# One scan over four head groups, a full-width state update and the low part of x on GpSimd in a gated recurrence ahead of two expert layers

### What is the reference?

```python
def _attn_ref(q, k, v, alpha) -> np.ndarray:
    B, H, S, D = q.shape
    state = np.zeros((B, H, D, D), dtype=np.float32)
    y = np.zeros_like(q)
    for t in range(S):
        state = alpha[:, :, t, :, None] * state + np.einsum('bhd,bhe->bhde', k[:, :, t], v[:, :, t])
        y[:, :, t] = np.einsum('bhd,bhde->bhe', q[:, :, t], state)
    return y.astype(np.float32)
...
    x = np.ascontiguousarray(attn_out.transpose(0, 2, 1, 3)).reshape(B * S, H * D)
    x = _moe_ref(x=x, **moe_kwargs)
    return _moe2_ref(x=x, **moe2_kwargs)
```

### What does the change do?

- In memory alpha, q and k stand in this order, and each group's row of 128 columns gets one column of zeros ahead of it: 129 columns (GP).
- One scan over all four groups replaces four. Where it meets a group's column of alpha zero, it multiplies by zero and adds one (first_ones), so it starts again from one. The backward scan does the same with last_inv, which holds the reciprocals in each group's last column; it reads alpha one column ahead.
- q_dec's instruction raises a semaphore of its own, s_qd, and ACT's copy to q_one waits for that one.
- The state is updated at full width: one sum and one product over 128 partitions and 384 columns. The blocks of other heads are multiplied by zero, with totals that POOL makes from a mask (own) and the last column of decay.
- POOL makes x_lo (low_part), one chunk earlier in the order than DVE did. Its split of the weights is now in two steps, after the low parts of the last batch's fourth and fifth iteration.
- v_one and its copies are gone: PE multiplies each head's probs by the 48 columns of v_sb that belong to it.

```diff
-        qka_sb = sb("qka_sb", [P, NB, 3, G, P], stack=inner)
+        qka_sb = sb("qka_sb", [P, NB, 3, G, GP], stack=inner)
...
-            def single_values(b, c):
-                n = c % NB
+            def total_decay(b, c):
+
                 pool.wait_ge(s_dec, b * C + c + 1)
-                pool.wait_ge(s_one, b * C + c + PRIMED)
-                pool.wait_ge(s_vin[n], 16 * (b * (C // NB) + c // NB + 1))
-                pool.sem_inc(s_mark, 1)
-                for r in range(2):
-                    ins = pool.tensor_copy(v_one[:, n, r, :, r * D:(r + 1) * D],
-                                           v_sb[:, n].rearrange("p (g e) -> p g e", g=G)[:, :, r * D:(r + 1) * D])
-                ins.then_inc(s_one, 1)
+                pool.wait_ge(s_st, b * (C - 1) + max(c - 1, 0) + PRIMED)
+                pool.tensor_tensor(totals[:, c % 2], own[:].unsqueeze(1).to_broadcast([P, G, 2 * D]),
+                                   decay[:, c % NB, :, P:GP].to_broadcast([P, G, 2 * D]), ALU.mult).then_inc(s_tot, 1)
+
+            def low_part(i, p):
+
+                pool.wait_ge(s_xc, 2 * i + 2)
+                pool.tensor_tensor(x_lo[:, :, bass.ts(i, P)], xT[:, p].rearrange("p (k t) -> p k t", k=KD),
+                                   x_hi[:, :, bass.ts(i, P)].bitcast(FP32), ALU.subtract).then_inc(s_xs, 1)
+
+            def batch(b, first, last):
+                for c in range(C):
+                    i = b * C + c
+                    if c + 1 < C - 1:
+                        total_decay(b, c + 1)
+                    elif c + 1 == C and not last:
+                        total_decay(b + 1, 0)
+                    if not (first and c == 0):
+                        low_part(i - 1, (c - 1) % 2)
+                    if last and c == C // 2:
+                        split_hi(0, 0, 0, True)
+                    if last and c == C // 2 + 1:
+                        split_lo(0, 0, 0)
...
-                act.wait_ge(s_dec, b * C + c + 1)
+                act.wait_ge(s_qd, b * C + c + 1)
...
-                for g in range(G):
-                    scan = dve.tensor_tensor_scan(decay[:, n, g], qka_sb[:, n, 2, g], zeros[:], 1.0,
-                                                  ALU.mult, ALU.add)
-                steps.link(scan)
...
+                flat = lambda a: a.rearrange("p g t -> p (g t)")
+                steps.link(dve.tensor_tensor_scan(flat(decay[:, n]), flat(qka_sb[:, n, 0]), flat(first_ones[:]), 0.0,
+                                                  ALU.mult, ALU.add))
+                dve.tensor_tensor(q_dec[:, n], qka_sb[:, n, 1, :, 1:GP], decay[:, n, :, 1:GP], ALU.mult).then_inc(s_qd, 1)
+                steps.link(dve.reciprocal(last_inv[:, :, P], decay[:, n, :, P]))
+
+                ahead = qka_sb[:, n].rearrange("p x g t -> p (x g t)")
+                steps.link(dve.tensor_tensor_scan(flat(inv[:])[:, ::-1], ahead[:, G * GP:0:-1],
+                                                  flat(last_inv[:])[:, ::-1], 0.0, ALU.mult, ALU.add))
+                dve.tensor_tensor(k_dec[:, n], qka_sb[:, n, 2, :, 1:GP], inv[:, :, 1:GP], ALU.mult).then_inc(s_dec, 1)
...
                 dve.wait_ge(s_kv, b * (C - 1) + c + 1 + PRIMED)
+                dve.wait_ge(s_tot, b * (C - 1) + c + 1)
...
+                new, kv = state[:, (c + 1) % NB], ps_kv[:, 0:G * 2 * D].rearrange("p (g e) -> p g e", g=G)
+                if c > 0:
+                    steps.link(dve.tensor_tensor(stsum[:], state[:, n], kv, ALU.add))
+                    kv = stsum[:]
+                dve.tensor_tensor(new, kv, totals[:, c % 2], ALU.mult).then_inc(s_st, 1)
...
                     for r in range(2):
-                        mm = pe.matmul(y, probs[:, p, r, g], v_one[:, n, r, g],
-                                       start=(c == 0 and r == 0), stop=(r == 1))
+                        head = slice((2 * g + r) * D, (2 * g + r + 1) * D)
+                        mm = pe.matmul(ps_y[:, head], probs[:, p, r, g], v_sb[:, n, head], start=(c == 0), stop=(c == 0 or r == 1))
...
+    chunks = np.stack([inputs["alpha"], inputs["q"], inputs["k"]]).reshape(3, B, G, 2, C, P, D)
+    qka = np.zeros((B, C, 2, D, 3, G, GP), chunks.dtype)
+    qka[..., 1:GP] = chunks.transpose(1, 4, 3, 6, 0, 2, 5)
```

More of the change, by code:

```diff
@@ L15 @@
 C = S // P
+GP = P + 1
 G = H // 2
@@ L95, in recurrence_and_experts @@
         inner = ExitStack()
-        qka_sb = sb("qka_sb", [P, NB, 3, G, P], stack=inner)
+        qka_sb = sb("qka_sb", [P, NB, 3, G, GP], stack=inner)
         v_sb = sb("v_sb", [P, NB, DM], stack=inner)
-        decay = sb("decay", [P, NB, G, P], stack=inner)
-        inv = sb("inv", [P, G, P], stack=inner)
+        decay = sb("decay", [P, NB, G, GP], stack=inner)
+        inv = sb("inv", [P, G, GP], stack=inner)
+        first_ones = sb("first_ones", [P, G, GP], stack=inner)
+        last_inv = sb("last_inv", [P, G, GP], stack=inner)
         q_dec = sb("q_dec", [P, NB, G, P], stack=inner)
@@ L107, in recurrence_and_experts @@
         state = sb("state", [P, NB, G, 2 * D], stack=inner)
-        stsum = sb("stsum", [P, G, D], stack=inner)
-        zeros = sb("zeros", [P, P], stack=inner)
+        stsum = sb("stsum", [P, G, 2 * D], stack=inner)
+        own = sb("own", [P, 2 * D], stack=inner)
+        totals = sb("totals", [P, 2, G, 2 * D], stack=inner)
         inner.close()
@@ L333, in _ @@
             pool.sem_inc(s_spl, PRIMED)
-            pool.sem_inc(s_one, PRIMED)
             pool.sem_inc(s_free, 2)
             pool.memset(q_one[:], 0.0)
-            pool.memset(v_one[:], 0.0)
-            pool.memset(state[:], 0.0)
+            pool.sem_inc(s_xs, PRIMED)
             pool.memset(zero[:], 0.0)
@@ L381, in split_part, with split_lo @@
                                    ALU.add).then_inc(s_pool, 1)
+            def split_lo(u, half, m):
+                hi, lo = split[half][m]
                 pool.wait_ge(s_pool, 2 * u + m + 2)
@@ L388, in split_unit @@
                     split_part(u, half, m, first)
[L390 to L399, removed]
+            total_decay(0, 0)
+            batch(0, True, False)
+            with pool.Fori(1, B - 1) as b:
+                batch(b, False, False)
+            batch(B - 1, False, True)
+            low_part(B * C - 1, (C - 1) % 2)
             split_part(0, 0, 1, True)
@@ L630, in _ @@
         def _(dve):
-            for primed in (s_st, s_ac, s_xs, s_pr, s_gl):
+            for primed in (s_st, s_ac, s_pr, s_gl):
                 dve.sem_inc(primed, PRIMED)
@@ L636, in _ @@
                 dve.memset(qka_sb[:, n], 1.0).then_inc(s_gap, 1)
-            dve.memset(zeros[:], 0.0).then_inc(s_gap, 1)
+            dve.memset(first_ones[:, :, 0:1], 1.0)
+            dve.memset(first_ones[:, :, 1:GP], 0.0)
+            dve.memset(last_inv[:, :, 0:P], 0.0)
+            dve.memset(own[:], 0.0).then_inc(s_gap, 1)
             dve.wait_ge(s_gap, NB + 1)
+            for r, base in HALVES:
+                dve.memset(own[base:base + D, r * D:(r + 1) * D], 1.0)
             def prepare(b, c):
@@ L676, in update @@
                 dve.wait_ge(s_kv, b * (C - 1) + c + 1 + PRIMED)
+                dve.wait_ge(s_tot, b * (C - 1) + c + 1)
                 if not (isinstance(b, int) and b == 0 and c == 0):
                     dve.wait_ge(s_y, b * C + c - 1 + PRIMED)
[L679 to L686, removed]
-                        steps.link(dve.tensor_tensor(stsum[rows], old, kv, ALU.add))
-                        ins = dve.tensor_tensor(new, stsum[rows], total, ALU.mult)
-                ins.then_inc(s_st, 1)
-            PREPARED, UPDATED = 3, 2
+                new, kv = state[:, (c + 1) % NB], ps_kv[:, 0:G * 2 * D].rearrange("p (g e) -> p g e", g=G)
[3 more added lines that the diff above has]
+                dve.tensor_tensor(new, kv, totals[:, c % 2], ALU.mult).then_inc(s_st, 1)
+            PREPARED, UPDATED = 3, 1
             def batch(b, first, last):
@@ L696, in batch @@
                     i, p = b * C + c, c % 2
-                    if not (first and c < 2):
-                        low_part(i - 2, p)
                     if c < C - 1:
```

25 lines of the change are left out of this document (7 added, 18 removed).

### What does the profiler show before the change?

The page is one execution under the profiler, slowest core; times in us unless marked ns, Lnnn a source line. Parts: engine busy times, 40 slices in busy tenths (PEclk is TensorE's granted clock), DMA queues, the critical chain, the costliest instruction groups (busy, mean ns, idle before and its releaser), DMA issues.

```text
span 2465.3 us, 42182 instructions
## 1 busy us (share of the span) xinstructions
PE 2363.7 (96%) x14791; PEld 2350.0 (95%) x14791; DVE 1110.0 (45%) x2128; ACT 692.1 (28%) x1247; POOL 460.1 (19%) x313
## 2 busy tenths in 40 slices
PE   6989999999999999999999999999993999999998
PEld 6989999999999999999999999999982999999998
DVE  8993355333333333333333333333444566666664
ACT  3442111111111111111111111111441555555554
POOL 2023012020120210202202012021125222232322
PEclk9999999999999999999999999999995999999999
DMA  6453000000000000000000000000322577676765
GB/s 140 104 135 115 0 26 26 0 26 0 26 26 0 26 0 26 26 0 26 26 0 26 0 26 26 0 26 0 65 29 59 183 225 222 224 224 224 224 224 134
DMA packets 49058, 177.92 MB, mean 72 GB/s; under 512 B 15328, under 2 KB 33760, under 8 KB 39040
## 3 DMA queue, kind: packets, MB, share of 16 engines
q1 hardware_dynamic: 34592, 153.04, 19.9%
q0 software_dynamic: 14432, 24.44, 4.4%
HBM read 154.01 MB, written 23.45 MB: 72 GB/s over the span
## 4 chain that ended last, share of the span: by engine, by line
PE 89%; DVE 6%; issue 2%; DMA 1%; ACT 1%; POOL 1%; another core or an unknown queue 1%; DVEq 0%; ACTq 0%; SPq 0%; POOLq 0%
PE bank L1088 43%; PE bank L1079 42%; DVE inv L656 1%; DVE decay L650 1%; PE bank L1196 1%; DVE probs L664 1%; PE bank L1135 1%; PE bank L997 1%; DMA slots<-record,places 1%; POOL slots L415 0%; PE bank L1129 0%; DVE state L688 0%; DVE stsum L687 0%; DVE x_lo L670 0%
## 5 line engine op out<-in xcount | busy, mean ns | idle before, releaser
L1088 PE MATMUL bank<-w_hi,h_hi 128*128 128x384 f32 x2032 | 687.0, 338 | 4.2 <-DVE h_lo L752 4.2
L1088 PE MATMUL bank<-w_lo,h_hi 128*128 128x384 f32 x2032 | 681.7, 335 | 0.0
L1088 PE MATMUL bank<-w_hi,h_lo 128*128 128x384 f32 x2032 | 681.0, 335 | 0.0
L523 ACT ACTIVATE h_hi<-bank 128x384 fp32r<-128x384 f32 x512 | 251.5, 491 | 1322.1 <-PE bank L1079 1304.1
L1079 PE MATMUL bank<-x_hi,w_hi 128*128 (+1 forms) x1536 | 516.8, 336 | 0.0
L1079 PE MATMUL bank<-x_lo,w_hi 128*128 (+1 forms) x1536 | 515.7, 336 | 0.0
L1079 PE MATMUL bank<-x_hi,w_lo 128*128 (+1 forms) x1536 | 515.6, 336 | 0.0
L752 DVE SCALAR_TENSOR_TENSOR h_lo<-bank,h_hi 128x384 fp32r<-128x384 f32 x512 | 284.8, 558 | 385.1 <-ACT h_hi L523 369.5
L763 DVE SCALAR_TENSOR_TENSOR acc<-bank,route,acc 128x384 f32 (+1 forms) x336 | 186.8, 612 | 588.8 <-PE bank L1088 588.8
L1088 PEld LDWEIGHTS bank<-w_hi,h_hi 128*128 128x128 f32 x2032 | 383.1, 189 | 4.7 <-issue 4.7
L1088 PEld LDWEIGHTS bank<-w_lo,h_hi 128*128 128x128 f32 x2032 | 383.1, 189 | 0.0
(11 more groups left out here) (154 smaller groups left out, 1950.5 us busy)
## 6 DMA issues: line engine op xcount, KB each, us to landing
raw<-wts SPq DMA_DIRECT2D x78, 1536.0 KB, 6.2
qka_sb<-qka SPq DMA_DIRECT2D x48, 288.0 KB, 4.7
out_dram<-zrow SPq DMA_DIRECT2D x1, 5376.0 KB, 18.1
v_sb<-v SPq DMA_DIRECT2D x24, 192.0 KB, 2.5
x<-acc SPq DMA_DIRECT2D x8, 576.0 KB
xg<-x,slot_in POOLq DMA_INDIRECT x62, 5.9
out_dram<-ys,slot_out POOLq DMA_INDIRECT x62, 6.9
x<-zrow SPq DMA_DIRECT2D x1, 768.0 KB, 18.6
```

Of the source, the lines that this page charges most:

```text
L523: act.activation(h_hi[:, f], ps_h[f][:, 0:TW], ACT.Relu).then_inc(s_hh, 1)
L1088: mm = pe.matmul(ps_o[s][:, 0:DM], hx, w, start=(first and n == 0), stop=(last and n == 2))
```

### How long did it take before?

| | |
|---|---|
| median of 3 runs | 2464.3 us (2458.3 to 2467.7) |
| the profiled execution | 2467.1 us, its span 2465.3 us |
| busy, share of the span | PE 96%, PEld 95%, DVE 45%, ACT 28%, POOL 19% |
| granted TensorE clock, mean | 0.982 |
| recurrence | from the start to 202.7 us, where the dense part's first products begin |
| chain that ended last, by engine | PE 89%, DVE 6%, others under 3% each |

### What was expected?

DVE was taken to bound the recurrence (43.91 us a batch), TensorE close behind. Savings of 14.5 to the last k_dec, 17.3 with the start, less 0.5 for the tail, gave 16.8, say 16.5: 2448 us, range 2438 to 2462.

### Did it help?

Change in run time: -0.86%.

The changed kernel takes 2440.9 us (median of 4 runs, 2438.6 to 2443.3), the kernel before in the same comparison 2466.0 (4 runs, 2458.3 to 2469.6): a ratio of 0.9914, 95% interval 0.9898 to 0.993, or 25.1 us less. The profiled execution took 2441.35 us, its span 2439.5.

The account below looks back on a forecast made before the run.

Parts of the forecast that it names:

- Scans: DVE's decay and inv scans, each joined from four into one: 1.19 us each, together 0.58 us less per chunk.
- the cheap bound of 0.86: Joined scan on DVE if a column costs 1.08 ns: 0.86 us per scan, the two saving 1.3 us.
- the first rival: TensorE becomes the bound, through scans at the cheap bound or low parts beside the mask: 2441 us, chance 0.22.
- Update: DVE's state update as one sum and one product of 384 columns: 1.10 us for 1.57, so -0.47 per full chunk.
- unhindered chunk of 6.19: A full chunk on DVE without POOL's holds: 6.19 us, from 7.71 less 0.47, 0.47 and 0.58.
- What POOL gives back: POOL's low part (0.93 us) and totals (0.8) hold DVE: full chunks 2 to 4 at 7.1 us, batch 40.1.
- The first split: POOL's first weight split in the last batch, right behind a low part, holds k_dec by 2.65 us.
- Start: First pass of the recurrence: scores start about 2.0 us earlier, update and prepare give 0.8, together -2.8 us.
- Tail: Last k_dec to first up product: TensorE's lower clock after about 3 us idleness costs +0.5 us; w2's split is covered.
- The sign that was to speak against it: TensorE in the profile after: the prediction is wrong if it shows no idle time in a chunk.
- Narrower products: TensorE's probs products, 96 to 48 columns: 0 to 0.1 us per chunk, hidden while DVE leads.
- The second rival: POOL's holds on DVE take everything back: a batch of 43.5 us, total 2458 us, chance 0.20.

Follow-up runs that it names:

- after: The changed kernel in its first profiled execution, against the kernel before: 2441.35 us profiled, median of the runs 2440.9 us, ratio 0.9914.
- changed_again: The changed kernel run again unaltered on the chip of the last experiments: 2434.4 us, ratio 0.9924 to the kernel before.
- low_on_vector: The changed kernel with x_lo made on DVE again, two chunks behind: 2438.8 us, ratio 0.9922 to the kernel before.
- no_low_part: The changed kernel without the subtraction for x_lo, which is zero throughout; POOL only raises the semaphore: 2434.2 us, ratio 0.9909 to the kernel before.
- before_low_on_gpsimd: The kernel before with x_lo moved to POOL, one chunk behind, four scans and halved update kept: 2467.0 us, ratio 1.0049 to the kernel before.

### Where the prediction held and where it failed

The steps are those of its sum, each against the traces of after and changed_again.

**Scans: held.** 1.22 and 1.23 us in all chunks that POOL doesn't touch, for a predicted 1.19, pitches 1.25 and 1.27 for 1.23. The rule of the Trainium skill (DVE: opcode table, instruction layouts, handler registers and perf-mode slots, Datapath and trigger behaviour) that the scan runs at half throughput agrees with these rows; the cheap bound of 0.86, on which the first rival leaned, is excluded.

**Update: held.** 0.58 and 0.48 in pitch where nothing holds it, 1.06 for 1.10. The unhindered chunk of 6.19 is seen in low_on_vector: 6.67 - 0.47 = 6.20. What the wider update is worth in the kernel's time is not tested by a run of its own.

**What POOL gives back: held.** low part 1.00 for 0.93, totals 0.84 for 0.8, the full chunks of the second and third batch 6.82 to 7.51, 7.17 in the mean, for 7.1. The holds fell elsewhere in detail: k_dec bears the low part's share more often than the inv scan (0.62), and the totals cost the state product 0.22 to 0.54. The first chunk takes 5.6 instead of 6.3 in the first two batches, but 6.57 and 6.75 in the last two, where DVE also waits for PE. In the second batch its low part reaches POOL only at 63.37, behind k_dec (63.31), waits for it itself (1.50) and leaves 0.22 to the next state product. The stretches beside their sums:

| stretch (before: counted from x_lo, with which a chunk began) | before | predicted | measured |
|---|---|---|---|
| second update of the first batch to the second batch | 36.6 | 33.8 | 33.76 (24.54 to 58.30) |
| second and third batch | 87.8 | 80.2 | 80.08 (58.30 to 138.38) |
| fourth batch to the end of the last k_dec | 34.4 | 30.3 | 28.35 (to 166.73) |
| from there to the first up product | 15.98 | 16.5 | 16.06 |

The batches agree in the mean, and part of that is luck: DVE alone would give 39.2 to 39.7 (changed_again, where it never waits), not 40.1. The other 1.3 of the 40.97 begin with the lower clock behind PE's pause at 91.92, which the sum didn't hold: DVE waits 0.80 for PE at 99.97, and in the next chunk POOL's instructions meet other ones of DVE (7.51 instead of 7.04). Over PE's floor of 38.7 (38.6 measured, where PE is always busy) DVE leads by 0.6 to 1.1, not 1.4.

**The first split: the step of the sum that failed.** The sum lets w_hi, right behind a low part, hold the last k_dec by 2.65 us. Timelines of POOL and DVE, after:

```profile
164.56 1.70 POOL L372 TENSOR_TENSOR x_lo<-xT,x_hi 128x384 fp32r<-128x384 f32 x1 [3.94 <-ACT x_hi L488]
166.21 3.20 POOL L401 TENSOR_TENSOR w_hi<-raw,zero 128x1536 fp32r<-128x1536 f32 x1
```

```profile
165.50 1.31 DVE L683 TENSOR_TENSOR k_dec<-qka_sb,inv 128x512 f32<-128x512 f32 x1
166.73 0.54 DVE L701 TENSOR_TENSOR stsum<-state,bank 128x384 f32<-128x384 f32 x1
167.30 2.52 DVE L703 TENSOR_TENSOR state<-stsum,totals 128x384 f32<-128x384 f32 x1
```

k_dec was waiting while x_lo ran, and went as soon as x_lo ended (166.26 to 166.81). w_hi, next on POOL, waited for it: 3.20 instead of 2.75. The hold fell on the state product (2.52), behind the last k_dec, and there it cost PE one wait of 0.76 for the mask. So the 2.65 of the sum are missing from the third row of the table. Its four chunks, 6.75, 7.40, 7.10 and 7.10, are 0.75 longer together than the 27.6 predicted, and 28.35 instead of 30.3 is what remains.

**Start: direction right, size short.** Predicted -2.8, measured -3.4 (second update 27.98 to 24.54). The scores began at 14.16 for 14.45 and took 3.31 instead of 3.78. A term was missed on the other side: the second scan of decay began 0.27 late, waiting for its load, and took 1.80 beside POOL's first totals.

**Tail: held.** +0.1 for +0.5. The 3 us of PE's idleness didn't come, since PE still had its backlog when the last k_dec was ready (it began the last key turns at 167.57, without a pause, 0.8 behind it); w2's split was covered.

**The sign that was to speak against it.** The prediction called itself wrong if PE showed no idle time in a chunk. In the second and third batch PE is idle only in the sixth, once in six chunks. By its own words the prediction would be wrong here; the runs say that the sign was badly chosen. PE works off what the short sixth and first chunk let pile up, while DVE needs 7.05 to 7.5 us for most full chunks. What sets the period is read from a whole batch: there PE ends up waiting for k_dec, and without POOL's low parts (no_low_part) the batch falls to PE's own 38.6. The forecast that DVE has no gaps held within the chunks; at the turn of the batches it waited for PE, as shown above.

**Narrower products: held.** PE's chunk is 6.75 us with 48 columns as with 96.

**The end of the sum.** The recurrence gave 19.9 us for 16.8: 1.9 from the last batch, 0.6 from the start, 0.4 from the tail, 0.2 from the rest. The prediction went on with 16.5, so 3.4 of the 7.1 us between 2448 and 2440.9 are the recurrence's. The other 3.7 don't come from it, and most likely not from the change: the profile from which the prediction started had 2262.6 us behind the recurrence, all others 2250.9 to 2257. That is also why the result lies at the number of the first rival (2441) without its mechanism: in the kernel after, DVE's k_dec still ends each of PE's waits in the steady part, and POOL's holds are there, as forecast; but the distance between the engines, 0.6 to 1.1 us a batch, is small enough that it was a near thing. The second rival (POOL takes everything back) fell in this kernel, where joined scans leave room, but in before_low_on_gpsimd, where x_lo moves alone, POOL took back more than the move gave.

The step that would have been worth more lay open in the prediction's own numbers: 6.19 for DVE's chunk and 0.47 for x_lo are 6.66, under PE's 6.75. Once the scans are joined, x_lo need not leave DVE at all.

### What carries over to other kernels?

Work that was moved to GpSimd off a full VectorE was not gone: while GpSimd read SBUF, VectorE's instructions with two SBUF inputs stood still. So price it by where it falls, and test the move alone. Add up first what the other edits free: when the second engine becomes the bound, a further relief of the first brings nothing, and its side effects stay. Before a gain in the total is put down to a change, compare landmarks ahead of and behind the code that changed; here a fifth of it wasn't the change's.

### What did the runs show of the hardware that I had not expected?

- The hold between the two engines goes in turns. A waiting DVE instruction goes when POOL's present one ends, even with another queued behind it on POOL, and then POOL waits: x_lo took 1.36, 1.50 and 1.70 where it came second, 1.00 alone. In these rows one POOL instruction holds one DVE instruction: w_hi a scan (2.57), w_lo a q_dec (3.74). A merged group of four scans was held three times over (7.73). The Trainium skill (SBUF — State Buffer, Who interferes with whom) says that the order of issue decides who blocks, and these rows agree.
- Short pauses of PE are dear, but not always. In after, the keys and scores took 0.98 and 3.30 behind 0.40 us of idleness at 91.92, and 1.12 and 3.12 behind 0.71 at 133.13, at a granted clock of 0.58 and 0.57; in changed_again, behind 0.38 and 0.78 at the same places, the clock stayed at 1.00. The batch that follows the first of these pauses was 40.97 in the one and 39.65 in the other.
